# Expert weights in quarters: four cast-loads of 1 MB per expert, and a wait for each

### Which function is being tuned?

```python
for b in range(B):
    prev_e = -1
    for s in range(S):
        fresh_e = int(np.argmax(logits[b, s]))
        if s == 0 or local_gate[b, s] < 0.5:
            e = fresh_e
        else:
            e = prev_e if prev_e >= 0 else fresh_e
        prev_e = e
...
        h = np.maximum(x[b, s] @ w1[e], 0.0)      # w1[e]: 512 x 1024
        out[b, s] = p[e] * (h @ w2[e])            # w2[e]: 1024 x 512
```

### What does the change do?

Each expert's high part comes in four loads of 1 MB, each with a semaphore of its own, in place of two of 2 MB. A subtraction waits for its own chunk alone. TensorE waits for each chunk before the products that use it. The products with w1 go contraction block by contraction block, both output halves within a block, where they went half by half.

```diff
-        high_loaded = [sem(f"high_loaded{i}") for i in range(2)]
+        high_loaded = [sem(f"high_loaded{c}") for c in range(CHUNKS)]
...
             def load_high(e, buf, i):
 
-                w, width = ((w1, FF), (w2, MODEL))[i]
-                dst = w_high[:, bass.ds(buf, 1), i * WCOLS:(i + 1) * WCOLS].rearrange("p o n -> p (o n)")
-                po.dma_start(rows_of(dst, width), batch_of(w, e).rearrange("o (k p) f -> p (o k) f", p=128)
-                             ).then_inc(high_loaded[i], 16)
+                for c in range(i * CHUNKS // 2, (i + 1) * CHUNKS // 2):
+                    dst = w_high[:, bass.ds(buf, 1), c * CHUNK:(c + 1) * CHUNK].rearrange("p o n -> p (o n)")
+                    po.dma_start(rows_of(dst, (FF, MODEL)[i]), raw_chunk(e, c)).then_inc(high_loaded[c], 16)
 
             def split(e, c, buf):
 
-                if c % (CHUNKS // 2) == 0:
-                    po.wait_ge(high_loaded[c // (CHUNKS // 2)], 16 * (e + 1))
+                po.wait_ge(high_loaded[c], 16 * (e + 1))
...
             def up(s):
                 pe.wait_ge(xin_split, s + 1)
                 e = expert_of(s)
-                pe.wait_ge(split_done, CHUNKS * e + CHUNKS // 2)
-                for half in range(2):
-                    for kk in range(KD):
+                for c in range(CHUNKS // 2):
+                    pe.wait_ge(split_done, CHUNKS * e + c + 1)
+                    for kk in range(c * KD // 2, (c + 1) * KD // 2):
                         at = slice(kk * 128, (kk + 1) * 128)
-                        ins = passes(bank[:, 1 + half, :], (x_high[:, at], x_low[:, at]),
-                                     weights(e, kk * FF + half * 512, 512), kk == 0, kk == KD - 1)
+                        for half in range(2):
+                            ins = passes(bank[:, 1 + half, :], (x_high[:, at], x_low[:, at]),
+                                         weights(e, kk * FF + half * 512, 512), kk == 0, kk == KD - 1)
                 ins.then_inc(ups_done, 1)
...
             def down(s):
...
-                pe.wait_ge(split_done, CHUNKS * e + CHUNKS)
-                for kk in range(KF):
-                    at = slice(kk * 128, (kk + 1) * 128)
-                    ins = passes(bank[:, 5, :], (h_high[:, at], h_low[:, at]),
-                                 weights(e, WCOLS + kk * MODEL, MODEL), kk == 0, kk == KF - 1)
+                for c in range(CHUNKS // 2):
+                    pe.wait_ge(split_done, CHUNKS * e + CHUNKS // 2 + c + 1)
+                    for kk in range(c * KF // 2, (c + 1) * KF // 2):
+                        at = slice(kk * 128, (kk + 1) * 128)
+                        ins = passes(bank[:, 5, :], (h_high[:, at], h_low[:, at]),
+                                     weights(e, WCOLS + kk * MODEL, MODEL), kk == 0, kk == KF - 1)
                 ins.then_inc(tiles_done, 1)
```

### What did one profiled run look like?

How to read it: one execution, slowest core, us unless ns; L and a number is a source line. 1 busy time by engine, 2 the same in 40 slices (tenths; PEclk the granted TensorE clock), 3 DMA queues, 4 the chain that set the end, 5 groups by cost and what they waited for, 6 DMA issues and landing times.

```text
span 604.9 us, 9972 instructions
## 1 busy us (share of the span) xinstructions
PE 550.4 (91%) x3274; PEld 466.9 (77%) x3274; DVE 265.5 (44%) x833; ACT 214.9 (36%) x478; POOL 246.6 (41%) x145
## 2 busy tenths in 40 slices
PE   7899999974789997999999999999699587999997
PEld 3789899862568886788888888878587386999986
DVE  4577777745722122021212221221112579998720
ACT  3577777741012112121212121221112454665421
POOL 1000000471177466636175577575743526522210
PEclk9799999985899999799999999999999788999999
DMA  5758489868179996978588797999761522210112
GB/s 179 183 167 223 138 267 321 278 200 264 35 225 388 308 334 241 357 291 294 177 309 287 263 356 262 351 285 350 234 222 33 170 54 65 75 62 36 53 66 91
DMA packets 62516, 128.42 MB, mean 212 GB/s; under 512 B 9408, under 2 KB 17600, under 8 KB 61952
## 3 DMA queue, kind: packets, MB, share of 16 engines
q1 hardware_dynamic: 38560, 68.43, 34.9%
q0 software_dynamic: 17136, 46.93, 24.3%
q10 hardware_dynamic: 6768, 12.36, 6.0%
HBM read 104.28 MB, written 23.41 MB: 211 GB/s over the span
## 4 chain that ended last, share of the span: by engine, by line
PE 44%; DMA 25%; POOL 14%; issue 7%; DVE 7%; SPq 2%; ACT 1%; POOLq 0%; ACTq 0%; PEldq 0%; DVEq 0%
PE bank L1159 26%; POOL w_low L566 10%; DMA w_high<-in_moe_w 8%; DMA stage<-in_moe_w 7%; PE bank L1176 6%; PE bank L1197 4%; DMA x_sorted<-gathered 3%; POOL gathered L602 2%; PE bank L1185 2%; DMA kT<-in_k 2%; DVE gate_acc L972 2%; PE bank L1220 2%; DMA gathered<-x_tokens,token_idx 1%; DMA vwin<-in_v 1%; PE bank L1372 1%
## 5 line engine op out<-in xcount | busy, mean ns | idle before, releaser
L566 POOL TENSOR_TENSOR w_low<-stage,w_high 128x2048 fp32r<-128x2048 f32 x32 | 146.5, 4587 | 98.9 <-DMA stage<-in_moe_w 56.6
L1159 PE MATMUL bank<-w_high,x_high 128*128 x184 | 75.6, 411 | 13.2 <-POOL w_low L566 10.6
L1015 ACT ACTIVATE probs<-shifted,negmax 96x128 f32<-96x128 f32 x192 | 66.4, 394 | 37.9 <-PE bank L1185 22.4
L1159 PE MATMUL bank<-w_high,h_high 128*128 x184 | 73.7, 401 | 1.3 <-DVE h_low L933 1.0
L1159 PE MATMUL bank<-w_high,x_low 128*128 x184 | 73.3, 398 | 0.0
L1159 PE MATMUL bank<-w_low,x_high 128*128 x184 | 73.2, 398 | 0.0
L1159 PE MATMUL bank<-w_high,h_low 128*128 x184 | 71.9, 391 | 0.0
L1159 PE MATMUL bank<-w_low,h_high 128*128 x184 | 71.8, 390 | 0.0
L919 DVE TENSOR_TENSOR x_low<-bank,x_high 128x512 fp32r<-128x512 f32 x25 | 17.3, 691 | 119.0 <-ACT x_high L1056 106.6
L1056 ACT CAST x_high<-bank 128x512 fp32r<-128x512 f32 x25 | 14.7, 587 | 154.0 <-PE bank L1283 154.0
L1072 ACT CAST h_high<-bank 128x1024 fp32r<-128x1024 f32 x25 | 25.4, 1017 | 115.6 <-PE bank L1311 108.7
(11 more groups left out here) (184 smaller groups left out, 1060.1 us busy)
## 6 DMA issues: line engine op xcount, KB each, us to landing
w_high<-in_moe_w POOLq DMA_DIRECT2D x16, 2048.0 KB, 15.0
stage<-in_moe_w SPq DMA_DIRECT2D x32, 1024.0 KB, 7.4
y_sorted<-y_sb ACTq DMA_DIRECT2D x25, 256.0 KB, 7.2
vwin<-in_v SPq DMA_DIRECT2D x4, 1560.0 KB, 7.2
x_sorted<-gathered SPq DMA_DIRECT2D x21, 256.0 KB, 16.9
x_in<-x_sorted ACTq DMA_DIRECT2D x21, 256.0 KB, 6.6
kT<-in_k SPq DMA_DIRECT2D x32, 152.0 KB, 4.7
out<-o_sb SPq DMA_DIRECT2D x18, 256.0 KB, 2.0
```

Of the source, the lines that this page charges most:

```text
L566: g.tensor_tensor(low, stage[:, c % 2, :], high.bitcast(F32), ALU.subtract).then_inc(split_done, 1)
L1015: a.activation(probs[:, j % 2, u, :], shifted[:, j % 2, u, :], ACT.Exp, bias=negmax[:, j % 2, u:u + 1], scale=-1.0).then_inc(exp_done, 1)
L1159: ins = mm(dst, l, r, start=first and i == 0, stop=last and i == 2)
```

### What were the times without the change?

| what | value |
|---|---|
| median of 3 runs | 605.35 us (600.86 to 609.49) |
| the profiled execution's own time | 606.63 us |
| its span in the trace | 604.9 us |
| TensorE (PE) busy | 550.4 us, 91% |
| GpSimd (POOL) busy | 246.6 us, 41% |
| PE matmuls of the experts that waited for `w_low` | 10.9 us, in 4 waits |
| `w_high` cast-loads, line 553 | 16 of 2048 KB, 14.1 us in GpSimd together, mean 885 ns, median 15.0 us to landing |
| raw loads into `stage`, line 349 | 32 of 1024 KB, median 7.4 us to landing |
| `w_low` subtractions, line 566 | 32, mean 4587 ns |

### What was expected?

The prediction took TensorE to bound the expert layer nearly everywhere. Products inside the waits 5.5, slow matmuls 3 and earlier loads 2, less 2 of costs, gave about 8.5 us saved: 597 us, range 587 to 606.

### What happened to the run time?

New time over old: 0.988, so faster.

Over 22 runs of each the changed kernel took 598.35 us in the median (594.32 to 604.96), the kernel before 606.21 us. The ratio is 0.988, with a 95% interval of 0.9853 to 0.9906: 7.3 us less. (The two medians are 7.9 us apart: executions more than 1.5% above the fastest of the same kernel are left out of all ratios and intervals, and no trace of one is used.) The profiled executions have spans of 604.9 and 596.3 us, 8.6 us apart.

A forecast was written before the change was run, and what follows sets the result against it.

The forecast's parts named there:

- the 12 matmuls inside each wait: First products with w1 of two experts: half the products run inside the wait, 2.7 us each, 5.5 us together.
- TensorE bounds the time nearly everywhere: Expert layer: TensorE sets the time nearly everywhere and waits for low weights only 10.9 us in all.
- The slow products: Matmuls behind the two long waits for w1: with shorter waits about 3 us of some 5 should go.
- The second wait was to shorten by 2 us more through earlier loads: Second long wait for w1: an earlier split lets raw loads start earlier, which may save another 2 us.
- The first quarter of a load in half the time: Last expert's w2, after 11.08 us of waiting for a 2 MB load: its first quarter should land at half the time.
- The split of the last chunk: Last expert's w2, split at 456.2 us before: the split ends some 4 us earlier, so the gain isn't lost there.
- The costs: 16 further cast-loads, some 14 us of GpSimd, perhaps 1 us reaching TensorE; two more waits per tile, another 1 us.
- the way to the slower side: GpSimd and loads, 345 to 456 us: seven issues cost 6.5 us, TensorE's added waits 4.6, less 5.5 saved: about 611 us.
- the look at the last w2: Last expert's w2: checked whether the gain is lost there; not so, as the split ends some 4 us earlier.
- the total of 8.5 us: Whole kernel: the sum of gains less costs, 5.5 + 3 + 2 - 2, about 8.5 us.

The follow-up runs named there:

- the w1 part alone: Kernel before with only a wait per chunk and the order by contraction block in the products with w1: 609.79 us, ratio 1.0046; once more for its trace, 609.08 us.
- the loads with the w2 part: Kernel before with loads of 1 MB, each subtraction waiting for its own chunk, and a wait per chunk in the products with w2: 607.16 us, ratio 1.0021.

### Why the prediction's time was right, and which of its steps was not

The forecast was 597 us, from 587 to 606; measured were 598.35 us, ratio 0.988. What follows judges each step of it.

The main cause of the gain is that TensorE waits less for the weights' low part, at all places in a row where it met a late chunk: 10.9 us of such waits before, 3.8 us after, and with the long wait in front of expert 2 went the slow products behind it, 8.31 us for 24 before and about full pace after. These sums of waits are of one execution each. The stage of the experts took 303.9 us before and 295.0 us after; what follows it took 132.9 us in both. No single part of the change does this. The wait per chunk in the products with w1 is needed: without it the rest of the change gave a ratio of 1.0021, with it 0.988. But by itself it gave 1.0046. TensorE's side alone (the finer waits for w1 and w2) gave 0.9936 and the loads of 1 MB alone 0.9945, about half of the gain each.

**The step that failed: the 12 matmuls inside each wait were counted as a gain of their own.** The prediction said that half the products with w1 now run inside the wait, 2.7 us each time, 5.5 us together, and took this for the main term. The two waits did shrink by 3.3 and 2.2 us (4.16 to 0.85 and 5.11 to 2.90), 5.5 us together. What it left out is the next wait in line. In the kernel before, the second half of expert 2's w2 was split at 262.9 us, and TensorE came to it at 263.7 us: 0.8 us of slack. These are GpSimd's rows for that w2, before and after:

```profile
253.78 9.15 POOL L566 TENSOR_TENSOR w_low<-stage,w_high 128x2048 fp32r<-128x2048 f32 x2 [4.13 <-DMA w_high<-in_moe_w]
...
251.37 9.26 POOL L564 TENSOR_TENSOR w_low<-stage,w_high 128x2048 fp32r<-128x2048 f32 x2
```

At the last w2 of the kernel before there was no slack at all: it was split at 456.2 us, and TensorE came at 456.1 us. Whatever comes off a wait for w1 beyond the slack at the next wait is handed on to a wait for w2, unless w2 comes earlier or is waited for in halves. With the w1 part alone the time was 609.79 us, ratio 1.0046 (1.0008 to 1.0083), and another execution of it showed no wait for w1 at expert 2 but 2.74 us for its w2, with 24 products of 7.36 us behind it, and 1.68 us for the last w2. The same came, more weakly, from the other end: with the idle time in front of expert 2 filled by matmuls of no use, its products ran at full pace, and TensorE waited 0.84 us at its w2, where it had not waited before. In the whole change both other parts take the hand-over up. The loads of 1 MB let both chunks of expert 2's w2 be split from 251.4 us on and not from 253.8 us, and the last w2 9.8 us earlier. And the first chunk can be used while the second is split: TensorE came to expert 2's w2 at 259.2 us, 1.4 us before its second chunk was split at 260.6 us, and did not wait.

The prediction began by saying that TensorE bounds the time nearly everywhere. That held only as a tie: from 300 to 456 us the chain that ended last went through loads and subtractions, and TensorE reached its end at the same time. So time taken off TensorE's waits alone could not all come through.

**The slow products: the size was right for one wait, none for the other.** I said that about 3 us of some 5 would go. Behind the wait for expert 2 about 2.5 of the 2.8 us went: 12 products took 3.00 us, where 2.74 is full pace. Behind the one for expert 7 nothing did: 24 products took 7.28 us before, 1.8 us more than at full pace, and after a wait of 2.90 us the remaining 12 took 4.61 us in place of 2.74, 1.9 us more. The granted clock was 0.67 over the 24 products after 4.16 us of idle time, and 1.00 over the same products where that idle time was filled. The Trainium skill, in "TensorE: Matmul & The Clock Gate", Part 1, section "What's actually happening", says that TensorE falls back to 1.2 GHz when it is idle and that 1.2 and 2.4 GHz are the only two levels; the filled wait agrees with the first. What full clock alone is worth isn't shown. With the waits filled the time was 608.74 us, ratio 1.0033 (0.9991 to 1.0075), but in its trace the matmuls of no use held the products of expert 7 up by some 3.5 us, from 434.4 us, when their weights were ready, to 438.0 us. Without that the stage of the experts would by my estimate have been some 3 us shorter than in the kernel before (304.5 less 3.5, against 303.9 us; the last w2 was split at 451.8 us, 4.4 us ahead of TensorE).

**The second wait was to shorten by 2 us more through earlier loads: this did not come as said.** Chunk 1 of expert 7 was ready 5.3 us earlier (430.6 against 435.9 us), but TensorE came 5.9 us earlier as well (425.1 against 431.0 us). The wait shrank by 2.2 us, which is less than the 12 products alone. In its place two waits went that I had not counted, 1.36 us at expert 6 and 0.28 us at the last w2.

**The first quarter of a load in half the time: too good.** A 2 MB load took 15.0 us in the median, a 1 MB load 12.6 us, and the last expert's first w2 chunk could be split 10.3 us after its issue, against 16.5 us for both. The Trainium skill, in "DMA: Bandwidth & Descriptors", section Bandwidth, has 6.15 us for 1 MB, as the time in which the DMA engines are busy, without the issuing. Here the measured 12.6 us from issue to landing decides. A load here has its twin, issued at once behind it, and the raw loads beside it; that these make the difference is likely but was not tested apart. The split of the last chunk ended 9.8 us earlier, where I had said 4; both put it ahead of TensorE, so that step's conclusion stands. With the loads alone the time was 602.25 us, ratio 0.9945.

**The costs were put too high.** I took 1 us for more issues and 1 us for more waits in TensorE's queue. The issues cost GpSimd 10.1 us more, and its idle time in front of the subtractions still fell, from 98.9 to 81.6 us. A tile without a wait took 12.25 us before and 12.26 us after, so the waits and the order cost nothing visible, where the way to the slower side had put 0.1 us on each of the two waits. The way to the slower side that I named, issues and waits eating the gain, did not come about; the real one, a gain handed on, was not in the text but for the look at the last w2.

So the total of 8.5 us met the measured 7.3 us in part by luck, because the misses offset each other: less at expert 7 and one slow tile at the start against the two small waits and costs that didn't arise. And it holds for the whole change only: the term that the prediction took for the largest is worth nothing without the others.

**What stays open.** Without the w1 part, the loads alone gave 0.9945 (0.9909 to 0.9982), and the loads with the w2 part 1.0021 (0.998 to 1.0062). One trace of each points to an answer. With the loads alone TensorE waited 2.76 us at w2 of expert 4, and the 24 products behind the wait ran slowly (TensorE's timeline, then the window of those products):

```profile
367.38 0.79 PE L1157 MATMUL bank<-w_high,h_high 128*128 x1 [2.76 <-POOL w_low L564]
```

```profile
367.38:375.94 8.56, 8.56 (x26) 6.76 (x27) 0.00 (x0) 0.00 (x0) 8.54 (x4) 0.65 0.68 226
```

It then met no wait at expert 7. With the finer waits for w2 added it lost only 1.48 us at expert 4, came earlier to expert 7, waited there for 5.81 us, and the 24 products behind that wait took 8.29 us. A gain handed on to a longer wait can so cost more than it was; the stage took 298.9 and 301.7 us. Whether this holds beyond these two executions isn't shown. Nor is it shown why the w1 part alone is slower than the kernel before rather than equal; the hand-over explains only the missing gain. One thing blurs all of this: the first expert product began anywhere from 165.6 to 174.3 us over these traces. In the three that had no filler and began after 172.6 us, chunk 1 of expert 2 was split about 1 us after TensorE's arrival, in the others 2 to 5 us after it, so waits of single traces compare badly. The shares of the w2 part and of the loads beside the others, 0.988 against 0.9932 and 0.9936 without them, are within the intervals.

### What carries over to other kernels?

Where an engine waits several times for one chain of loads, look at the slack at each later wait before counting what comes off the first: here it was 0.8 us at the next and none at the last, and the part that shortens the first wait gave nothing alone and 1.4% beside the others. Make all waits of one chain finer together, with the loads behind them, and test a part both alone and as the one left out. A wait's price is its length plus the slow products behind it, but neither is money in hand while the data bound what follows. And whoever fills idle time with matmuls of no use should check in the trace that they end before the data come: here they overran both times, and the run could not say what the clock alone was worth.

### What did the runs show of the hardware?

- 24 products took 8.31 us after 4.16 us of idle TensorE, 8.29 us after 5.81 us and 7.36 us after 2.74 us, and 5.5 us with the idle time filled. After 0.85 us idle, 12 took 3.00 us; after 2.90 us, 4.61 us. The price doesn't follow the length of the wait: 7.28 us after 5.11 us, but 8.56 us after 2.76 us.
- A 128x128 fp32 matmul of the identity by itself took 0.228 us, and four fp32 transposes of the same size 0.44 us, 0.11 us each: the price of one wasn't that of the other.
- Cutting a 2 MB cast-load in two brought the median time to landing from 15.0 to 12.6 us only, and GpSimd's time for one issue from 885 to 768 ns only.
